# A float32 attention and two-layer expert chain on one core: the first stage's projections as one float32 matmul each in place of three two-part products

### Which function is being tuned?

```python
# attention in chunks of 64: batch 8, heads 8, seq 576, head_dim 64
scores = scale * np.matmul(q_c, k_c.transpose(0, 1, 2, 4, 3))
scores = scores - np.max(scores, axis=-1, keepdims=True)
attn = np.exp(scores)
attn = attn / (np.sum(attn, axis=-1, keepdims=True) + 1e-09)
out = np.matmul(attn, v_c)
# first stage: 4608 tokens, d_model 512, d_ff 2048
h = x @ w_in
g = np.where(h > 0.0, h, 1.0 * (np.exp(np.minimum(h, 0.0)) - 1.0))   # the ELU
y = g @ w_out
# second stage: 4608 tokens, d_model 512, d_ff 1536
gate = 1.0 / (1.0 + np.exp(-(y @ w_gate)))
val = y @ w_val
z = gate * val @ w_out2
```

### What does the change do?

The weights `w1`, the attention's output `x` and the ELU's result `act_g` stay plain float32, and each product of `three` in the first stage becomes one float32 matmul. The rounding and subtracting of `w1`, `x` and the ELU's result are gone from ScalarE, VectorE and GpSimd; what is left for `x` is one copy by ScalarE (from PSUM in the first tile, from `stage` in the others). The ELU's result has four buffers where it had two. The order of the blocks is the same, and so is the second stage.

```diff
-        weights = at_room("weights", [P, WEIGHTS], 0, F32R)
-        raw1_at = [at_room(f"raw1_{f}", [P, BLK1], BLK1 * (2 * f + 1)) for f in range(FB1)]
-        x_hi = at_room("x_hi", [P, KT, TOK], 32768, F32R)
-        x_lo = at_room("x_lo", [P, KT, TOK], 34816, F32R)
+        w1_at = [at_room(f"w1_{f}", [P, BLK1], BLK1 * (2 * f + 1)) for f in range(FB1)]
+        x_in = at_room("x_in", [P, KT, TOK], 32768)
...
-        act_hi = at_room("act_hi", [P, 2, TOK], 45056, F32R)
-        act_lo = at_room("act_lo", [P, 2, TOK], 46080, F32R)
-        act32 = at_room("act32", [P, 2, TOK], 47104)
+        act_g = at_room("act_g", [P, 4, TOK], 45056)
...
             def project_up(...):
                 for kt in range(KT):
                     if f == 0:
-                        pe.wait_ge(x_lo_ready, KT * n_split + kt + 1)
-                    cols = slice(kt * P, (kt + 1) * P)
-                    last = three(dst, ((hi[:, cols], x_hi[:, kt, :]), (lo[:, cols], x_hi[:, kt, :]),
-                                       (hi[:, cols], x_lo[:, kt, :])), kt == 0, kt == KT - 1)
+                        pe.wait_ge(x_ready, KT * tile + kt + 1)
+                    last = nc.tensor.matmul(dst, w1_part(f, kt * P, P), x_in[:, kt, :], start=kt == 0, stop=kt == KT - 1)
...
             def project_up_first(f, first_group, groups):
                 toks = slice(first_group * P, (first_group + groups) * P)
-                pe.wait_ge(w1_lo_ready, split_count(f, 0))
...
+                pe.wait_ge(w1_loaded[f], 16)
+                pe.wait_ge(x_ready, first_group + groups)
+                for kt in range(KT):
+                    last = nc.tensor.matmul(up_bank(f, True)[:, toks], w1_part(f, kt * P, P), x_in[:, kt, toks],
+                                            start=kt == 0, stop=kt == KT - 1)
...
             def y_block(tile, f):
-                pe.wait_ge(g_lo_ready, FB1 * tile + f + 1)
-                if isinstance(tile, int) and tile == 0:
-                    pe.wait_ge(w1_lo_ready, split_count(f, 1))
-                hi, lo = hi1(f, UP, DM), lo1(f, UP, DM)
+                pe.wait_ge(g_ready, FB1 * tile + f + 1)
                 for d in range(KT):
-                    cols = slice(d * P, (d + 1) * P)
-                    last = three(bank[d][:, :], ((hi[:, cols], act_hi[:, f % 2, :]), (lo[:, cols], act_hi[:, f % 2, :]),
-                                                 (hi[:, cols], act_lo[:, f % 2, :])), f == 0, f == FB1 - 1)
+                    last = nc.tensor.matmul(bank[d][:, :], w1_part(f, UP + d * P, P), act_g[:, f % 4, :],
+                                            start=f == 0, stop=f == FB1 - 1)
...
                     if kind == "up":
                         dve.wait_ge(h_done, n + 1)
+                        wait(dve, y_done, n - 3)
                         nc.vector.tensor_scalar(half, pre[:, :], 0.0, None, ALU.min).then_inc(min_done, 1)
-                        if f == FB1 - 1 and not last:
-                            split_x(tile + 1)
```

More of the change, by code:

```diff
@@ L84, in at_room @@
             return nc.alloc_sbuf_tensor_at(name, shape, dt, offset=room_at + 4 * at)
-        WEIGHTS = 2 * BLK1 * FB1
-        weights = at_room("weights", [P, WEIGHTS], 0, F32R)
-        raw1_at = [at_room(f"raw1_{f}", [P, BLK1], BLK1 * (2 * f + 1)) for f in range(FB1)]
-        x_hi = at_room("x_hi", [P, KT, TOK], 32768, F32R)
-        x_lo = at_room("x_lo", [P, KT, TOK], 34816, F32R)
+        w1_at = [at_room(f"w1_{f}", [P, BLK1], BLK1 * (2 * f + 1)) for f in range(FB1)]
+        x_in = at_room("x_in", [P, KT, TOK], 32768)
         qk_in = at_room("qk_in", [P, GROUPS, 2, HEADS, CHUNK], 36864)
@@ L147, in up_bank @@
             return bank[6 + f % 2 if first and f in (2, 3) else UP_BANK + f % 2]
[L150 to L155, removed]
         qk_loaded = [sem(f"qk_loaded{g}") for g in range(GROUPS)]
@@ L167, in attention_moe_program @@
         id_zeroed, id_ready, table_in = sem("id_zeroed"), sem("id_ready"), sem("table_in")
-        w1_hi_ready, w1_lo_ready = sem("w1_hi_ready"), sem("w1_lo_ready")
         scores_done, max_done, shifted, exp_done = sem("scores_done"), sem("max_done"), sem("shifted"), sem("exp_done")
@@ L173, in attention_moe_program @@
         attn_done, x_staged = sem("attn_done"), sem("x_staged")
-        x_hi_ready, x_lo_ready = sem("x_hi_ready"), sem("x_lo_ready")
+        x_ready = sem("x_ready")
         h_done, min_done, elu_exp, g_ready = sem("h_done"), sem("min_done"), sem("elu_exp"), sem("g_ready")
-        g_hi_ready, g_lo_ready, y_done, y_evac = sem("g_hi_ready"), sem("g_lo_ready"), sem("y_done"), sem("y_evac")
+        y_done, y_evac = sem("y_done"), sem("y_evac")
         t_ready, op_hi_ready, op_lo_ready = sem("t_ready"), sem("op_hi_ready"), sem("op_lo_ready")
@@ L183, in attention_moe_program, with w1_part @@
         a_used, z_bank_done, z_evac_act, z_evac_dve = sem("a_used"), sem("z_bank_done"), sem("z_evac_act"), sem("z_evac_dve")
[L185 to L192, removed]
+        def w1_part(f, at, n):
+            return w1_at[f][:, at:at + n]
         W_OP = (0, 4, 1, 5, 3, 2, 6)
@@ L276, in load_w1 @@
             def load_w1(f):
-                sp.dma_start(raw1(f, 0, BLK1), w1[f, :, :]).then_inc(w1_loaded[f], 16)
+                sp.dma_start(w1_part(f, 0, BLK1), w1[f, :, :]).then_inc(w1_loaded[f], 16)
             W1_AHEAD = 8
@@ L346, in _ @@
                                     base=0, pattern=[[-1, P]], channel_multiplier=1).then_inc(id_ready, 1)
[L348 to L352, removed]
             for g in range(GROUPS - 1):
@@ L359, in _ @@
                                         ALU.mult).then_inc(probs_ready, 1)
[L360 to L364, removed]
             def sums(piece):
@@ L416, in _ @@
         def _(act):
[L417 to L420, removed]
             def round_op(span, j):
@@ L440, in stage_x, with move_x @@
                     nc.scalar.activation(by_chunk(stage, 2 * b + h), src, ACT.Copy).then_inc(x_staged, 1)
-            def round_x(split):
+            def move_x():
                 for kt in range(KT):
-                    nc.scalar.activation(x_hi[:, kt, :], stage[:, kt, :], ACT.Copy).then_inc(x_hi_ready, 1)
+                    nc.scalar.activation(x_in[:, kt, :], stage[:, kt, :], ACT.Copy).then_inc(x_ready, 1)
             def attention(tile, t, at):
@@ L458, in elu_exp_step @@
                 act.wait_ge(min_done, FB1 * tile + f + 1)
[L459 to L465, removed]
+                nc.scalar.activation(act_g[:, f % 4, :], act_g[:, f % 4, :], ACT.Exp).then_inc(elu_exp, 1)
             def moe1_tile(tile, first=False, last=False):
@@ L472, in moe1_tile @@
                             act.wait_ge(h_done, FB1 * (tile + 1))
-                            round_x(tile + 1)
+                            move_x()
                         elu_exp_step(tile, f)
@@ L476, in moe1_tile @@
                         attention(tile + 1, t, FIRST_ATTENTION_AT if first else ATTENTION_AT)
-                    if kind == "up":
-                        round_g(tile, f)
                     if kind == "down" and before and not first:
@@ L482, in moe1_tile @@
                             nc.scalar.activation(stage[:, kt, :], bank[kt][:, :], ACT.Copy).then_inc(y_evac, 1)
-                    if first and kind == "up":
-                        for n in range(SPLIT_EARLY + 2 * f, min(SPLIT_EARLY + 2 * f + 2, len(SPLITS))):
-                            round_w1(n)
                     if last and t in OPS_AT:
@@ L552, in moe2_span, with move_first_x @@
                         evacuate_z(span - 1)
-            def round_first_x(g):
+            def move_first_x(g):
                 act.wait_ge(attn_done, g + 1)
-                nc.scalar.activation(by_chunk(x_hi, g), right(FIRST_DUO[g]).rearrange("p c (a s) -> p c a s", a=PAIRS),
-                                     ACT.Copy).then_inc(x_hi_ready, 1)
+                nc.scalar.activation(by_chunk(x_in, g), right(FIRST_DUO[g]).rearrange("p c (a s) -> p c a s", a=PAIRS),
+                                     ACT.Copy).then_inc(x_ready, 1)
             act.wait_ge(id_ready, 1)
@@ L565, in _ @@
                     copy_probs_T(g, probs_T[0], left(FIRST_DUO[g - 1]), PAIRS)
-                    round_w1(g - 1)
-                    round_first_x(g - 1)
+                    move_first_x(g - 1)
             copy_probs_T(GROUPS, probs_T[0], left(FIRST_DUO[GROUPS - 1]), PAIRS)
-            round_first_x(GROUPS - 1)
-            for n in range(GROUPS - 1, SPLIT_EARLY):
-                round_w1(n)
+            move_first_x(GROUPS - 1)
             moe1_tile(0, first=True)
@@ L618, in normalise @@
                                         ALU.mult).then_inc(probs_ready, groups)
[L620 to L624, removed]
             def attention(tile, t, at):
@@ L635, in moe1_tile @@
                     n = FB1 * tile + f
-                    pre, half = up_bank(f, first), act32[:, f % 2, :]
+                    pre, half = up_bank(f, first), act_g[:, f % 4, :]
```

(30 more changed lines are left out.)

### Where does the old version spend its time?

The page is one execution under the profiler, slowest core; times in us unless marked ns, Lnnn a source line. Parts: engine busy times, 40 slices in busy tenths (PEclk is TensorE's granted clock), DMA queues, the critical chain, the costliest instruction groups (busy, mean ns, idle before and its releaser), DMA issues.

```text
span 1692.7 us, 26007 instructions
## 1 busy us (share of the span) xinstructions
PE 1683.8 (99%) x10302; PEld 1479.1 (87%) x10302; DVE 809.1 (48%) x1269; ACT 501.4 (30%) x869; POOL 309.8 (18%) x263
## 2 busy tenths in 40 slices
PE   8999999999999999999999999999999999999999
PEld 7888888888888888888889999999999999999998
DVE  4655455556556454544343444444435345344434
ACT  4443332323332333323331232232232223223222
POOL 4443322222213120001201021020021002102000
PEclk9999999999999999999999999999999999999999
DMA  8124333332323240001275445445446444544541
GB/s 330 63 85 165 116 133 115 102 124 87 130 84 136 81 139 25 25 0 62 88 301 214 173 178 203 175 181 199 174 161 220 171 172 174 205 173 145 196 173 38
DMA packets 42098, 241.88 MB, mean 143 GB/s; under 512 B 4032, under 2 KB 4032, under 8 KB 30656
## 3 DMA queue, kind: packets, MB, share of 16 engines
q1 hardware_dynamic: 42048, 241.19, 39.4%
HBM read 193.99 MB, written 47.19 MB: 142 GB/s over the span
## 4 chain that ended last, share of the span: by engine, by line
PE 98%; DMA 1%; DVE 0%; SPq 0%; ACT 0%; issue 0%; POOL 0%; DVEq 0%
PE banks L828 64%; PE banks L922 31%; PE banks L795 1%; PE banks L778 1%; PE banks L786 1%; PE banks L850 1%; DMA raw<-in_w 1%; SPq L228 0%; SPq L225 0%; DVE value L668 0%; POOL expd L358 0%; DVE u L662 0%; DVE a_ring L673 0%; ACT stage L541 0%; DVE z_rows L767 0%
## 5 line engine op out<-in xcount | busy, mean ns | idle before, releaser
L922 PE MATMUL banks<-x_op,ring 128*128 128x384 f32 x3024 | 540.1, 336 | 0.6 <-ACT first_product L500 0.5
L922 PEld LDWEIGHTS banks<-x_op,ring 128*128 128x128 f32 x3024 | 528.6, 188 | 8.2 <-ACT first_product L500 1.1
L828 PE MATMUL banks<-act_hi,weights 128*128 128x512 f32 x1152 | 356.8, 391 | 0.0
L828 PE MATMUL banks<-x_hi,weights 128*128 128x512 f32 x1128 | 350.5, 392 | 0.0
L828 PE MATMUL banks<-wo,a_ring 128*128 128x512 f32 x1296 | 308.0, 391 | 0.0
L828 PEld LDWEIGHTS banks<-wo,a_ring 128*128 128x128 f32 x1296 | 242.2, 188 | 48.0
L828 PEld LDWEIGHTS banks<-act_hi,weights 128*128 128x128 f32 x1152 | 214.8, 188 | 45.0
L662 DVE TENSOR_TENSOR u<-first_product,banks 128x384 f32<-128x384 f32 x144 | 79.8, 554 | 356.0 <-PE banks L922 355.1
L828 PEld LDWEIGHTS banks<-x_hi,weights 128*128 128x128 f32 x1128 | 209.4, 188 | 43.1
L828 PE MATMUL banks<-act_lo,weights 128*128 128x512 f32 x576 | 224.3, 389 | 0.0
L828 PE MATMUL banks<-x_lo,weights 128*128 128x512 f32 x564 | 219.6, 389 | 0.0
(11 more groups left out here) (66 smaller groups left out, 1032.5 us busy)
## 6 DMA issues: line engine op xcount, KB each, us to landing
ring<-gv_scratch SPq DMA_DIRECT2D x72, 1792.0 KB, 7.3
gv_scratch<-prep_parts SPq DMA_DIRECT2D x24, 896.0 KB, 4.5
qk_in<-in_qk SPq DMA_DIRECT2D x36, 512.0 KB, 5.4
v_rows<-in_v SPq DMA_DIRECT2D x36, 256.0 KB, 4.3
y_scratch<-stage SPq DMA_DIRECT2D x9, 1024.0 KB, 5.0
y_in<-y_scratch SPq DMA_DIRECT2D x6, 1536.0 KB, 6.8
raw<-in_w SPq DMA_DIRECT2D x16, 512.0 KB, 9.3
out<-z_rows SPq DMA_DIRECT2D x5, 1536.0 KB, 11.6
```

The costliest lines, as they stand in the source:

```text
L828: last = nc.tensor.matmul(dst, stationary, moving, start=start and j == 0, stop=stop and j == 2)
L922: last = nc.tensor.matmul(dst, w_parts[:, a, :], x_parts[:, b, :], start=BEGINS[j] and k == 0 and i == 0, stop=k == KH - 1 and i == 2, ski ...
```

### How long did it take before?

| what | before |
|---|---|
| time, median of 3 | 1693.01 us |
| the profiled execution's own time | 1694.54 us |
| its span in the trace | 1692.7 us |
| TensorE matmul, busy | 1683.8 us (99%), 10302 records |
| TensorE weight load, busy | 1479.1 us (87%) |
| VectorE, busy | 809.1 us (48%) |
| ScalarE, busy | 501.4 us (30%) |
| GpSimd, busy | 309.8 us (18%) |
| mean granted TensorE clock | 0.998 of full speed |
| chain of work that ended last | TensorE 98% of the span: L828 64%, L922 31% |

### What happened to the run time?

Run time went up by 11.9%.

| what | before | after |
|---|---|---|
| time, median of 4 | 1693.09 us | 1894.33 us (1893.93 to 1894.38) |
| ratio to before | | 1.1189, 95% interval 1.1169 to 1.1208 |
| span of the profiled execution | 1692.7 us | 1892.5 us |
| VectorE / ScalarE / GpSimd, busy | 809.1 / 501.4 / 309.8 us | 663.6 / 396.9 / 258.8 us |

The change made the kernel 201.2 us slower, while it took 146 us of work from VectorE, 105 from ScalarE and 51 from GpSimd.

What follows compares the result with a forecast made beforehand. The prediction took TensorE alone to bound the first stage: 1152 products at 0.88 us for one float32 matmul against 0.68 for three float32r ones add 230 to 233 us, giving 1924 us, range 1895 to 1965.

Steps and rivals of the forecast that it cites:

- What sets the time, that TensorE alone does: First stage: TensorE's matmuls are busy for all 130 of 130 us at full clock, VectorE 71 and ScalarE 41.
- two passes of two cycles a column: First-stage float32 matmul, priced from the attention's 64x64 products: two records each, 53 ns for 64 columns in each record.
- The rival that the prediction named: First-stage float32 matmul streams one column a cycle, 0.454 us each, kernel near 1433 us; chance of a faster kernel 0.06.
- the 14 ns: Fixed time added to each pass of a first-stage 512-column float32 matmul, 427 + 14 ns, giving 0.88 us a matmul.
- The 15: Attention's 64x64 products: 17 ns a record, four side by side, 68 ns for 64 columns, 15 over two cycles a column.
- a microsecond or two at the start: All that less rounding and subtracting on VectorE, ScalarE and GpSimd and the shorter ELU chain would be worth.

### Why was the prediction right in direction and some 30 us too high?

- What sets the time, that TensorE alone does, in the first stage: right. It is busy for all of 130 us at full clock before and after, and the time follows its matmuls.
- The main cause of the slower kernel: one float32 matmul of 128x128 by 128x512 takes 0.858 us where the three float32r matmuls that it replaced take 0.680 together. With the matmul alone swapped, and all rounding, subtracting, waits and buffers of the kernel before kept, the kernel took 1898.12 us against 1693.21; its blocks ran 1029.93 us from the first full-width one to the second stage, exactly as long as in the changed kernel and 200.9 us longer than in the kernel before. 1136 products in that stretch, each 0.1785 us dearer, are 203 us, within 2 of that.
- That the price is the type's and not that of issuing one matmul in place of three: with the same single matmul left in float32r the kernel took 1492.77 us, 405 less than in float32, although TensorE then waited for other engines.
- The reading that a float32 matmul is two passes of two cycles a column, four cycles a column in all: right. It was read from small 64x64 products of the attention and hung on four of them running side by side; the starts of their records, in fours 58 ns apart, bear that out. The trace shows two records for each float32 matmul, and those of 512 and 256 columns took 429.3 and 215.6 ns: 213.7 ns for 256 columns more. The rival that the prediction named, one cycle a column and a kernel of 1433 us, is out.
- The step that failed is the 14 ns that were put on top of each of the two passes, "2 x (427 + 14) = 0.88 us". The number was taken from float32r matmuls (14 over at 512 columns) and from the 64x64 products (15 over), and neither carries over: the float32 record of 512 columns has 2.6 ns over its 426.7, at 256 columns 2.3. The 15 were a misreading, too. They came from the whole length of a burst, 1.09 us for 64 records, with the hand-overs at its ends; inside it a four takes 58 ns, 5 over its 53.3. That the two readings met at 14 to 15 was chance. With 2 x 429.3 = 0.8585 us the same sum is 1693 + 1152 x (0.8585 - 0.680) = 1899 us; the forecast said 1924, and the kernel took 1894.33, 0.7 below the low end of its range, 1895 to 1965. The mechanism was right and this one term was too large, which is 25 of the 30 us; the rest is the earlier start and small differences between blocks.
- What the lighter engines give, "a microsecond or two at the start": right in size, 1.9 us between the two profiled executions, but in part by luck. The profiled execution of the kernel before ran at a granted clock of 0.50 from 16.9 to 23.7 us and has a span of 1692.7 us; two other executions of that kernel, at a mean clock of 1.000, have 1690.0 and 1690.2, so that these 1.9 us need not come from the lighter engines at all. Against the kernel with the matmul alone swapped the start was 3.55 us earlier, and 1.8 of these are the clock, too: there the first 8 half-width records ran at 0.52 of full speed and took 3.69 us, where they take 1.89 at 1.00. That these engines are off the path in the rest of the stage is shown: 130 us less of VectorE's busy time (794.0 to 663.6 us) moved nothing there.

### What carries over to other kernels?

Splitting float32 operands into float32r parts takes time off TensorE: three float32r matmuls of 512 columns cost 0.680 us and one float32 matmul 0.858, so the split pays as long as TensorE is the limit and the other engines have room to make the parts; they had it here. Price a matmul of another type by its steps between starts at the width that will run, read inside a run of equal matmuls and not over a whole burst, and keep what a column costs apart from what a matmul costs: the first scales, the second belongs to the type and the width that it was read at. Work taken off engines that are not the limit brings only what it shortens before the limiting engine starts.

### What did the runs show of the hardware that was not expected?

A float32r matmul of 256, 384 or 512 columns takes some 13 to 14 ns over its stream (120, 174 and 227 ns), a float32 record of 256 or 512 columns 2.3 to 2.6. At 128 columns both types meet at 111.6 and 111.7 ns. What the 13 ns of float32r are isn't shown by these runs. That they are a load which the stream nearly hides is unlikely, since they are the same at 256 columns as at 512; that the floor at 128 columns is the weight load is argued from its being the same for streams of 53 and 107 ns, and no run changed the weights' size by itself. Nor is 111.6 ns the least that such a step can be. The attention's transposes, one float32 record of 128 columns each with a load of 128 columns, step by 109 ns in the trace of the kernel with narrow float32 matmuls: seven steps and a last record of 0.27 us make the 1.04 us of this line. Whether a transpose's record is like a matmul's in the rest, no run shows.

```profile
334.66 1.04 PE L719 MATMUL banks<-identity,expd 128*128 128x128 f32 x8
```

Float32 matmuls of 64x64 run four at a time: in the middle of a burst four records of 64 columns start every 58 ns.

With one float32r matmul a product, where TensorE had gaps, its granted clock fell as well. Two stretches of that run's timeline of TensorE:

```profile
304.97 1.08 PE L837 MATMUL banks<-x_hi,weights 128*128 128x512 f32 x4
306.05 1.20 PE L876 MATMUL banks<-act_hi,weights 128*128 128x512 f32 x4
...
401.56 1.47 PE L837 MATMUL banks<-x_hi,weights 128*128 128x512 f32 x4 [2.42 <-DVE act L648]
403.36 2.08 PE L876 MATMUL banks<-act_hi,weights 128*128 128x512 f32 x4 [0.34 <-DVE act_lo L650]
405.35 2.08 PE L837 MATMUL banks<-x_hi,weights 128*128 128x512 f32 x4
407.22 1.91 PE L876 MATMUL banks<-act_hi,weights 128*128 128x512 f32 x4
```

Four matmuls of 512 columns take 1.08 to 1.20 us in one place and 1.91 to 2.08 in the other, behind a gap of 2.42 us. Their columns alone are 4 x 213 = 0.85 us at the level of 2.4 GHz and 4 x 427 = 1.71 at 1.2, so the second stretch ran at the lower one; from 405 to 409 us the granted clock is 0.50. The mean granted clock of that stage was 0.80 to 0.85 in its windows of 100 us between 100 and 600 us, and 1.00 again where TensorE was full, from 700 us on. A gap of 2.24 us at the end of that stage was followed by matmuls at 1.00, so one gap of that length does not always bring the clock down. How much of the 1492.77 us the lower clock cost, no run shows.
